# The network's output step and the row transposes behind the tie ranks, in TensorE's order of a loaded phase

### What does this kernel compute?

```python
def _moe_ref(x, w_gate, w1, w2):
    N, D = x.shape                      # 4352, 128
    E = w_gate.shape[1]                 # 8
    cap = N // E                        # 544
    logits = x @ w_gate
    order = np.argsort(-logits.flatten())
    assigned = -np.ones(N, dtype=np.int64)
    counts = np.zeros(E, dtype=np.int64)
    for idx in order:                   # highest logit first
        tok, e = (int(idx) // E, int(idx) % E)
        if assigned[tok] >= 0 or counts[e] >= cap:
            continue
        assigned[tok] = e
        counts[e] += 1
...
    for e in range(E):
        mask = assigned == e
        out[mask] = np.maximum(x[mask] @ w1[e], 0.0) @ w2[e]    # 128 -> 1024 -> 128
...
# x is the attention's output; then, on the result:
    logits = x @ phi                    # 32 slots, softmax over tokens and over slots
    slot_input = softmax_over_tokens(logits).T @ x
    slot_out = two-layer network of each expert on its 4 slots
    return softmax_over_slots(logits) @ slot_out
```

### What was edited?

`fill(LAST)` and `outputs` move behind the two matmuls of the tie ranks and the one of `base_ready`. `turn_rows` stays behind `outputs`. In phases 0 and 1 there is no network, so both calls do nothing there, and TensorE's order is the old one.

```diff
                     fill(WHILE_DIGIT[l])
                     if listing and l == 2:
                         list_members(i - 1)
-                fill(LAST)
-                if network:
-                    outputs(i - 2)
                 pe.wait_ge(S["tie_ready"], i + 1)
                 pe.matmul(psum[:, 1, 0:TILES], before[:], tie[:], start=True, stop=True)
                 pe.matmul(psum[:, 1, TILES:2 * TILES], ones_b[:], tie[:], start=True, stop=True)\
...
                 pe.wait_ge(S["above_row_ready"], i + 1)
                 pe.matmul(psum[:, 0, BASE:BASE + EXPERTS], ones_h[0:J, :], above_row[0:J, :], start=True, stop=True)\
                     .then_inc(S["base_ready"], 1)
+                fill(LAST)
+                if network:
+                    outputs(i - 2)
                 if listing:
                     turn_rows(i - 1)
```

### What did one profiled run look like?

How to read it: one execution, slowest core, us unless ns; L and a number is a source line. 1 busy time by engine, 2 the same in 40 slices (tenths; PEclk the granted TensorE clock), 3 DMA queues, 4 the chain that set the end, 5 groups by cost and what they waited for, 6 DMA issues and landing times.

```text
span 390.9 us, 7915 instructions
## 1 busy us (share of the span) xinstructions
PE 320.5 (82%) x2611; PEld 236.8 (61%) x2611; DVE 232.2 (59%) x925; ACT 91.6 (23%) x189; POOL 89.8 (23%) x106
## 2 busy tenths in 40 slices
PE   6999999133234998889899888888979999999986
PEld 4799999122123666656666666566667777755552
DVE  2334779878898678497568668878875100302352
ACT  3220244000000211311221131141132343323332
POOL 5000100000014004505302340550545354403100
PEclk8799999755555899699689879999959999999999
DMA  7999823200121013012111201211201313000308
GB/s 230 352 363 340 267 54 109 67 2 1 37 73 29 24 33 79 15 37 70 31 29 44 65 21 40 69 34 37 73 20 50 90 41 105 9 0 3 62 3 228
DMA packets 50183, 31.60 MB, mean 81 GB/s; under 512 B 9072, under 2 KB 47600, under 8 KB 50160
## 3 DMA queue, kind: packets, MB, share of 16 engines
q1 hardware_dynamic: 47600, 28.52, 24.8%
q0 software_dynamic: 2560, 2.79, 2.9%
HBM read 26.28 MB, written 5.01 MB: 80 GB/s over the span
## 4 chain that ended last, share of the span: by engine, by line
PE 42%; DVE 16%; issue 7%; ACT 2%; DMA 2%; POOL 1%; DVEq 0%; ACTq 0%; POOLq 0%
PE psum L516 13%; PE psum L524 12%; DVE feats L1050 4%; PE psum L542 3%; PE psum L753 2%; PE psum L555 2%; PE psum L547 2%; PE psum L568 2%; DVE feats L1017 2%; ACT vone L809 1%; PE psum L674 1%; DMA vone<-slot_logits_by_token 1%; PE psum L601 1%; POOL slot_logits_by_token L375 1%; DVE partial L1133 1%
## 5 line engine op out<-in xcount | busy, mean ns | idle before, releaser
L516 PE MATMUL psum<-kq_sb 128*128 128x272 f32 x256 | 84.9, 452 | 3.9 <-ACT kq_sb L795 3.9
L524 PE MATMUL psum<-v_flat,kq_sb 128*128 128x272 f32 x256 | 78.2, 418 | 0.4 <-ACT v_flat L802 0.4
L365 POOL DMA_INDIRECT kq_sb<-x_by_token,tokens x40 | 41.8, 1045 | 145.4 <-DVE tokens L1026 132.9
L802 ACT ACTIVATE v_flat<-psum 128x544 f32<-128x544 f32 x64 | 39.9, 624 | 131.2 <-PE psum L516 131.2
L516 PEld LDWEIGHTS psum<-kq_sb 128*128 128x128 f32 x256 | 49.6, 211 | 14.2 <-ACT kq_sb L795 4.5
L375 POOL DMA_INDIRECT slot_logits_by_token<-kq_sb,tokens x40 | 41.2, 1030 | 68.9 <-ACT kq_sb L814 59.2
L524 PEld LDWEIGHTS psum<-v_flat,kq_sb 128*128 128x128 f32 x256 | 46.2, 195 | 9.9 <-ACT v_flat L802 2.2
L601 PE MATMUL psum<-mask_pad,feats 128*128 128x32 bf16 (+1 forms) x490 | 22.8, 179 | 26.5 <-DVE feats L1050 22.9
L1050 DVE TENSOR_TENSOR feats<-digit_pad,steps 128x640 bf16<-128x640 int16 (+1 forms) x86 | 43.8, 543 | 0.5
L601 PEld LDWEIGHTS psum<-mask_pad,feats 128*128 128x128 bf16 x490 | 19.1, 99 | 35.0 <-DVE found L1150 12.3
L898 DVE TENSOR_TENSOR feats<-ab 128x2048 f32<-128x2048 f32 (+1 forms) x10 | 19.6, 1964 | 16.1 <-ACT ab L765 8.9
(11 more groups left out here) (223 smaller groups left out, 452.5 us busy)
## 6 DMA issues: line engine op xcount, KB each, us to landing
u_sb<-u SPq DMA_DIRECT2D x16, 512.0 KB, 8.4
kq_sb<-w SPq DMA_DIRECT2D x128, 64.0 KB, 1.9
kq_sb<-kT SPq DMA_DIRECT2D x4, 512.0 KB, 6.1
v_flat<-v SPq DMA_DIRECT2D x4, 512.0 KB, 7.1
kq_sb<-qT SPq DMA_DIRECT2D x4, 512.0 KB, 5.8
x_by_token<-x SPq DMA_DIRECT2D x4, 512.0 KB, 3.2
out<-x SPq DMA_DIRECT2D x8, 256.0 KB, 2.6
kq_sb<-x_by_token,tokens POOLq DMA_INDIRECT x40
```

Source lines behind the costliest of these rows:

```text
L365: pool.indirect_dma_start(out=xg[0:rows, b, :], out_offset=None, in_=x_dram, in_offset=bass.IndirectOffsetOnAxis(ap=tokens[0:rows, which, ...
L516: mm = pe.matmul(psum[:, 2 + 2 * (f % 2) + half, 0:HALF], w1_sb[:, f * P:(f + 1) * P], xsT[:, half * HALF:(half + 1) * HALF], start=True, ...
L524: mm = pe.matmul(psum[:, 6 + half, 0:HALF], w2_sb[:, f, :], hT[:, f % 2, half * HALF:(half + 1) * HALF], start=f == 0, stop=f == CHUNKS - 1)
L802: act.activation(hT[:, f % 2].rearrange("p (b t) -> p b t", b=2), psum[:, 2 + 2 * (f % 2):4 + 2 * (f % 2), 0:HALF], ACT.Relu)\
```

### What were the times without the change?

| | us |
|---|---|
| median of 3 runs (lowest to highest) | 401.31 (395.96 to 401.67) |
| the profiled execution's own time | 392.62 |
| its span in the profile | 390.9 |
| TensorE busy | 320.5 (82%) |
| VectorE busy | 232.2 (59%) |
| ScalarE busy | 91.6 (23%) |
| GpSimd busy | 89.8 (23%) |
| share of the span on the chain that ended last: TensorE | 42% |
| share of the span on the chain that ended last: VectorE | 16% |

### What was expected?

TensorE's own order was taken to set the time at the loaded seams. Four seams at 1.0 us and a fifth at some 0.3 us gave 401.3 + 4.3 = 405.6 us, rounded to 405.5, range 399.5 to 410.

### Faster or slower?

Change in run time: +2.1%.

The changed kernel takes 406.9 us (median of 10 runs, 405.62 to 408.32), the kernel before 401.14 us beside it (10 runs, 395.77 to 401.82). The ratio is 1.0208, with a 95% interval of 1.0155 to 1.026: slower, by 5.8 us between the medians, and the interval leaves open whether by more or by less than 2%. The kernel before scatters over 6 us from run to run, so this difference has a different size in each set of runs: in a later set it was 8.8 us between the medians (407.13 against 398.31 us, ratio 1.0269, interval 1.0213 to 1.0325). The ratios and their intervals leave out runs more than 1.5% above the fastest run of the same kernel, the medians do not, so the two do not divide out exactly.

The account below looks back on a forecast made before the run.

Parts of the forecast that it names:

- the forecast rise: Over the whole kernel: four seams at 1.0 us and a fifth at some 0.3 us give 4.3 us more.
- TensorE's own order sets the time at the seam, and VectorE's earlier mask shortens nothing: Between loaded phases: mask ready at 226.35, but TensorE first works through products begun at 226.75, the first eight taking 3.50 us.
- The product starts 1.3 us later, 0.3 us come back where the ranks stood, 1.0 us a seam remain: At four loaded seams: last product begins at about 221.75 instead of 220.46; `outputs`, transposes and first products follow 1.0 us later.
- The last seam costs 0.3 us more: At the fifth seam, where VectorE's list of members was the wait: some 0.3 us more.
- The clock is uncertain, with no term of its own in the sum: TensorE's clock behind the seams: more standing still may lengthen low stretches, other places of it may spare some; no size summed.
- The other side: Three loaded seams that ran at the low clock run at full speed, each sparing about 2.7 us: 397.5 us.
- The price put on a low seam: Per low-clock seam about 2.7 us: 1.4 us on eight products, an estimate of as much on their neighbours.

### Why was the prediction right, and which of its steps were not?

The main cause of the slowdown is the place of the last product. It stood in the time in which VectorE makes the tie mask; the change put it behind a wait for that mask. At each seam between two loaded phases TensorE now stands still for 0.94 us, then ranks the ties, and only then does the product, and everything behind it follows later. With the product put back ahead of the wait, and `outputs` alone left behind the ranks, the kernel took 398.4 us, against 397.6 us of the kernel before beside it and 406.9 to 407.1 us of the whole change. The rest of the slowdown is TensorE's clock, which was granted at its lower level for longer.

The prediction said 405.5 us, within 399.5 to 410, and the kernel took 406.9 us. It gave 0.82 to a change within 2%; the measured ratio, 1.0208, lies just outside, and its interval lies on both sides of that line. That the time is so near is in part luck: the forecast rise was 4.3 us on a base of 401.3 us, and the measured rise was 5.8 us in that set of runs and 8.8 us in a later one, in which the kernel before took 398.3 us. Point by point:

- *TensorE's own order sets the time at the seam, and VectorE's earlier mask shortens nothing.* Right. At the fourth of these seams of the changed kernel the mask is ready 4.5 us before the products that stand ahead of the next count begin, and VectorE then waits 8.75 us for that count.
- *The product starts 1.3 us later, 0.3 us come back where the ranks stood, 1.0 us a seam remain.* Right. With TensorE kept busy by filler matmuls whose results nobody reads, so that both orders ran at 2.4 GHz, `outputs` began 2.82 us behind the last level's flags matmul instead of 1.55, and the time from one such matmul to that of the next phase was 30.95 us instead of 29.95. Moving `outputs` itself was no loss: with it alone moved the seam took 29.77 us, since the tie ranks then ran during ScalarE's copy of the network's output.
- *The last seam costs 0.3 us more.* Wrong in sign. There TensorE used to wait for VectorE's new list of members (1.16 us of waiting in the old order with fillers); with the ranks earlier that wait is gone, and the stretch took 24.78 us instead of 25.08. The order as a whole therefore costs 4 x 1.0 - 0.3 = 3.7 us, not 4.3.
- *The clock is uncertain, with no term of its own in the sum.* This is the term that was mis-sized, at nothing. The order explains 3.7 us of 5.8; the remaining 2.1 us, and 5.1 of the 8.8 us in the later set, are what the clock makes of it, by subtraction. In the changed kernel's trace the granted clock fell to 0.50 at all five loaded seams, in that of the kernel before at four. At two of the five it fell right behind the new gap of 0.94 us, so that the product took 1.27 us instead of 0.73 and the first ten matmuls of `outputs` 2.17 instead of 1.26, and these two seams were the longest (36.08 and 36.14 us against 34.77 and 35.12). With four filler matmuls in the new gap and nothing else changed, the kernel took 391.4 us instead of 407.1, and three of the five seams stayed at the full clock.
- *The other side: seams that ran at the low clock run at the full one, and the time is 397.5 us.* It did not come about: no seam of the changed kernel ran at the full clock. The price put on a low seam, 2.7 us, was near for the old order and low for the new one: the fall cost 2.9 us at a seam of the old order with fillers, and 3.8 to 5.2 us at the seams of the changed kernel (34.77 to 36.14 us against 30.95).

TensorE's short pauses at the seams (0.94, 0.70 and 0.76 us) and the clock belong together in these runs: with the pauses filled the kernel before took 384.8 us instead of 397.6, and the changed kernel 386.1 us. The Trainium skill, in "TensorE: Matmul & The Clock Gate", section "A second HAM failure mode: psum-queue depth-cycling", describes a kernel whose engine was idle for short times between groups of matmuls often enough that the clock went up and down. The run with the new gap filled agrees (391.4 against 407.1 us).

What stays open: how the 2.1 us divide over the seams, and whether it is the closed pauses or the added matmuls by which fillers hold the clock up. An early fall is not the new gap's alone: with only `outputs` moved and no fillers, a gap of 0.29 us in its place, the clock also fell at about the start of `outputs` at the first two seams. The only trace of the kernel before is of an execution of 392.6 us, 8.5 us faster than its median, in which the clock did not fall at one of the seams; in it the falls cost 12.3 us, in the changed kernel's trace 22.3 us (each seam against that order's full-clock seam).

### What carries over to other kernels?

Before work is moved behind a wait, ask what it was hiding: here 0.7 us of matmuls covered the time that another engine needed for its answer, and a wait that had been free became 0.94 us of standing still, at each of five seams. Giving the other engine its answer earlier is worth nothing where the engine that reads its result has its own work queued ahead of the read. On an engine with a granted clock, price a new gap twice, once as the gap and once at the low clock for what stands behind it, and compare orders seam by seam at a level clock, since medians mix the two.

### What did the runs show that was not expected?

Fillers that do no work made every order faster: the kernel before went from 397.6 to 384.8 us with seven bf16 matmuls of 512 columns at each of five seams, a ratio of 0.9645. One gap was enough for much of it: four fillers in the new gap of the changed kernel made it 15.8 us faster than without and 6.9 us faster than the kernel before. A full busy time did not guard against a low clock: in the old order with fillers the clock was at 0.69 over a stretch at one seam in which TensorE was busy for 10.95 of 11.00 us, while the other four seams stayed at the full clock. And with only `outputs` moved, one filler ahead of the ranks and four behind the transposes gave 384.7 us, the same as the old order with seven, though the clock still fell at two of its five seams.
